# Attention's probability-value products as two column halves of 64 tokens, with the second g spread in front of them

## The edit

Each head's product is made as two, for tokens 0 to 63 and 64 to 127: 64 columns of `pmat` as the stationary operand, and the result goes to partitions 0 to 63 or 64 to 127 of the same bank. The moving operand is the same for both. The second g spread is issued ahead of all products of the unit, and no longer between the even and the odd heads (in unit 1 it stays behind them).

```diff
+                if not last and u != 1:
+                    spread_g(i, r + 1, 1)
                 for s in range(2):
                     pe.wait_ge(p_done, 8 * i + (2 * r + s + 1))
                     for h in range(s, HEADS, 2):
-                        if h == 1 and not last and u != 1:
-                            spread_g(i, r + 1, 1)
-                        mm = pe.matmul(ps_in[:, h * V1:(h + 1) * V1], pmat[:, h, :], v41[j][:, h, :], start=True, stop=True)
+                        for t in range(2):
+
+                            rows = slice(t * HALF, (t + 1) * HALF)
+                            mm = pe.matmul(ps_in[rows, h * V1:(h + 1) * V1], pmat[:, h, rows], v41[j][:, h, :],
+                                           start=True, stop=True)
                 mm.then_inc(in_ready, 1)
```

## What the kernel has to compute

```python
batch, n_heads, seq, head_dim = (2, 8, 768, 40)
for t in range(S):
    m_new = np.maximum(f_gate[:, :, t] + m, i_gate[:, :, t])
    f_stab = np.exp(f_gate[:, :, t] + m - m_new)
    i_stab = np.exp(i_gate[:, :, t] - m_new)
    m = m_new
    C = f_stab[:, :, None, None] * C + i_stab[:, :, None, None] * np.einsum('bhd,bhe->bhde', vt, kt)
    n = f_stab[:, :, None] * n + i_stab[:, :, None] * kt
    h_tilde = np.einsum('bhde,bhe->bhd', C, qt)
    nq = np.einsum('bhd,bhd->bh', n, qt)[:, :, None]
    denom = np.maximum(np.abs(nq), 1.0)
    o = 1.0 / (1.0 + np.exp(-o_gate[:, :, t]))
    y[:, :, t] = o * h_tilde / denom
```

## Baseline

| | us |
|---|---|
| median of 3 runs | 599.28 |
| lowest, highest run | 596.26, 1157.31 |
| span of the profiled execution | 609.6 |
| TensorE busy in that span | 596.7 (98%) |
| VectorE, ScalarE, GpSimd busy | 306.2, 215.0, 199.4 |
| probability-value products in the trace (line 539) | 192 records, from 19.4 to 90.2 us |

### Profiler output for the unedited kernel

How to read it: one execution, slowest core, us unless ns; L and a number is a source line. 1 busy time by engine, 2 the same in 40 slices (tenths; PEclk the granted TensorE clock), 3 DMA queues, 4 the chain that set the end, 5 groups by cost and what they waited for, 6 DMA issues and landing times.

```text
span 609.6 us, 10939 instructions
## 1 busy us (share of the span) xinstructions
PE 596.7 (98%) x4081; PEld 587.4 (96%) x4081; DVE 306.2 (50%) x700; ACT 215.0 (35%) x469; POOL 199.4 (33%) x221
## 2 busy tenths in 40 slices
PE   9999999999999999999999999999999998999996
PEld 9999998999999999999999999999989998899996
DVE  8455876223323322332332335876644498965472
ACT  6424575213312311321331231231305385646341
POOL 4243648111101101101110110242241567775461
PEclk9657999999999999999999999999989998999999
DMA  8743653981011011101101100111124657664400
GB/s 234 182 127 110 183 206 122 360 331 48 0 47 48 4 43 47 47 1 47 47 0 47 47 13 37 48 52 75 48 73 136 227 161 247 230 235 161 144 16 16
DMA packets 21699, 64.78 MB, mean 106 GB/s; under 512 B 3354, under 2 KB 11267, under 8 KB 21536
## 3 DMA queue, kind: packets, MB, share of 16 engines
q1 hardware_dynamic: 19744, 60.24, 30.9%
q0 software_dynamic: 1920, 4.07, 1.8%
HBM read 53.42 MB, written 13.01 MB: 109 GB/s over the span
## 4 chain that ended last, share of the span: by engine, by line
PE 87%; ACT 3%; DVE 3%; DMA 2%; issue 2%; POOL 1%; SPq 0%; POOLq 0%; DVEq 0%; ACTq 0%
PE bank L583 27%; PE bank L598 9%; PE bank L600 9%; PE bank L599 9%; PE bank L586 4%; PE bank L585 4%; PE bank L539 4%; PE bank L755 3%; PE bank L754 3%; PE bank L753 3%; PE bank L493 2%; PE bank L670 2%; PE bank L482 2%; PE bank L527 2%; PE bank L519 1%
## 5 line engine op out<-in xcount | busy, mean ns | idle before, releaser
L877 ACT ACTIVATE h_hi<-bank 128x384 fp32r<-128x384 f32 x192 | 94.7, 493 | 304.9 <-PE bank L586 304.9
L1336 DVE SCALAR_TENSOR_TENSOR h_lo<-bank,h_hi 128x384 fp32r<-128x384 f32 x192 | 105.8, 556 | 113.8 <-ACT h_hi L877 113.2
L990 POOL TENSOR_TENSOR w_lo_odd<-stage,w_hi_odd 128x512 fp32r<-128x512 f32 x24 | 31.3, 1303 | 147.0 <-DVE w_hi_odd L1286 119.6
L990 POOL TENSOR_TENSOR w_lo_even<-stage,w_hi_even 128x512 fp32r<-128x512 f32 x24 | 32.3, 1345 | 119.0 <-DVE w_hi_even L1286 105.4
L583 PE MATMUL bank<-xt_hi,w_hi_even 128*128 (+2 forms) x192 | 64.7, 337 | 3.2 <-DVE h_lo L1336 2.1
L583 PE MATMUL bank<-xt_hi,w_hi_odd 128*128 128x384 f32 (+2 forms) x192 | 63.2, 329 | 1.3 <-DVE h_lo L1336 1.3
L583 PE MATMUL bank<-xt_hi,w_lo_even 128*128 (+2 forms) x192 | 63.1, 329 | 0.0
L583 PE MATMUL bank<-xt_lo,w_hi_even 128*128 (+2 forms) x192 | 63.1, 329 | 0.0
L583 PE MATMUL bank<-xt_lo,w_hi_odd 128*128 128x384 f32 (+2 forms) x192 | 61.8, 322 | 0.0
L583 PE MATMUL bank<-xt_hi,w_lo_odd 128*128 128x384 f32 (+2 forms) x192 | 61.8, 322 | 0.0
L1345 DVE SCALAR_TENSOR_TENSOR acc<-bank,prob,acc 128x320 f32 (+1 forms) x36 | 19.9, 552 | 81.6 <-PE bank L600 81.6
(11 more groups left out here) (213 smaller groups left out, 1392.2 us busy)
## 6 DMA issues: line engine op xcount, KB each, us to landing
stage<-w_moe SPq DMA_DIRECT2D x48, 704.0 KB, 4.1
kvq<-kvq_tok SPq DMA_DIRECT2D x10, 516.0 KB, 4.6
slot_rows<-empty_row SPq DMA_DIRECT2D x1, 4632.0 KB, 23.2
x_slot<-slot_rows SPq DMA_DIRECT2D x24, 193.0 KB, 4.2
qk_pair<-qk_pair_t SPq DMA_DIRECT2D x24, 192.0 KB, 3.5
sig<-o_tok SPq DMA_DIRECT2D x4, 480.0 KB, 5.0
out<-empty_row SPq DMA_DIRECT2D x2, 960.0 KB, 19.7
wg_rows<-w_gate_rows SPq DMA_DIRECT2D x1, 1280.0 KB, 9.6
```

The costliest lines, as they stand in the source:

```text
L877: act.activation(h_hi[:, f, :], ps_h[f % 3][:, 0:BLOCK], ACT.Relu).then_inc(h_hi_done, 1)
L990: return pool.tensor_tensor(w1_lo[w][:, :, cols], raw1[:, 0:2, :], w1_hi[w][:, 0:2, cols].bitcast(F32), ALU.subtract)
L1336: dve.scalar_tensor_tensor(h_lo[:, f, :], ps_h[f % 3][:, 0:BLOCK], 0.0, h_hi[:, f, :].bitcast(F32), ALU.max, ALU.subtract).then_inc(h_done, 1)
```

## Timing with the edit

The kernel needs nearly the same time, 0.3% less.

| | before | after |
|---|---|---|
| median of 20 runs, us | 599.22 | 595.40 |
| lowest, highest run, us | 595.88, 1157.31 | 593.59, 597.34 |
| ratio, 95% interval | | 0.997 [0.9956, 0.9984] |
| span of the profiled execution, us | 609.6 | 595.4 |
| its mean granted clock | 0.964 | 0.987 |

The kernel became 0.3% faster, about 2 us: the ratio compares only executions within 1.5% of the fastest of the same kernel, and so leaves out the slow ones of before (one of 1157.31 us, five from 605 to 609 us). The two profiled executions are 14.2 us apart, and that isn't the worth of the change: the one of before has a long stretch at the low clock in attention. So the two are compared unit by unit, and not by their spans.

The account below looks back on a forecast made before the run. The prediction took TensorE to bound attention. It weighed -6 us (0.45), 0 (0.25) and +9 us (0.3), leaned slightly to overlap with near -2 us from 599.3, and forecast 597.5 us, range 590 to 608.

Parts of the forecast that it names:

- TensorE bounds attention, so what the products gain is on the path: Attention: TensorE is busy 6.00 of 6 us in 62 to 68 us, so the products' gain or loss is on the path.
- Counting the first 4.7 units nearly double for their low clock: Attention: 4.7 units mostly at the low clock count nearly double; with 7.3 at the high one, some 16.5 full-clock units.
- A record may take some 40 ns if the halves overlap, 51 if they don't, 68 if the count of instructions bounds it: Probability products, 1.64 us a unit before: 40 ns gives 0.36 us less, 51 ns no change, 68 ns 0.54 us more.
- The rival that each instruction costs as much as one of the scores (68 ns): Probability products: a record can't go below the scores' 68 ns; 2.18 us a unit, +9 us in all; chance 0.3.
- The moved spread hardly waits: Second g spread in attention: exponentials take 1.5 us, state products and transposes between last 1.63 us, so it hardly waits.
- VectorE's work off the path: Attention: VectorE gets its decays earlier through the moved spread, which is off the path; no size given.
- 0.45 for -6 us, 0.25 for 0, 0.3 for +9: Probability products: halves side by side, -6 us; loads one after another at half cost, 0; 68 ns a record, +9 us.
- the case that came true, overlap: Probability products: column halves work side by side, some 40 ns a record, 0.36 us less a unit, -6 us; chance 0.45.
- the count of units: Attention: 7.3 units at the high clock and 4.7 counted nearly double make some 16.5 full-clock units.

## Review

### Why the prediction was right, and where its steps were not

**The main cause.** As two column halves, a unit's probability-value products take 1.06 us of TensorE at the high clock (2.4 GHz) and no longer 1.64 us, and TensorE bounds attention, so a steady unit (one of 12 chunks of 128 tokens) falls from 5.09 to 4.59 us. Units 0 to 2 don't pass this on; unit 3 and those behind it do. In two executions with a high clock throughout attention, one with whole products everywhere and one with halves from unit 4 on, TensorE starts the state product of unit 3 at the same time (32.91 and 32.99 us) and the first expert product at 75.8 and 71.9 us: 4.0 us, for the eight units. With halves in units 4 to 11 alone the kernel had a ratio of 0.9928 [0.9894, 0.9962] to the one before, with halves in units 0 to 3 alone 1.0018 [0.9985, 1.0052]. The last number doesn't say that the early units give nothing: that kernel's execution reached the first expert product at 74.7 us, 1.1 us earlier than with whole products, and then took 523.7 us to the end, the longest of all. With halves everywhere the nine units from 3 on should give about 4.5 us (9 x 0.5, an estimate); the measured 0.3% is about 2 us. The profiles show 2 us or so lost again behind attention, and why is only in part shown.

**"TensorE bounds attention, so what the products gain is on the path": right from unit 3's products on, wrong before.** The unit 3 state product starts at 32.91 us with whole products and at 32.91 us with halves too (in the kernel that makes all first halves of a group of heads and then all second ones, also at the high clock): there TensorE waits for VectorE's sum (`total`), 0.25 us with whole products and 0.82 us with halves. In both chains that sum stands behind GpSimd's `osc` and VectorE's `x_tok`. What units 0 to 2 save is spent in that wait. The profile of before couldn't show it, because its low clock there made TensorE the slowest. Counting the first 4.7 units nearly double for their low clock was the wrong step: at the high clock three of them return nothing, and the changed kernel was at the low clock for only about 3 us at a time.

**"A record may take some 40 ns if the halves overlap, 51 if they don't, 68 if the count of instructions bounds it": the first was right and still too careful.** It takes 33 ns. The rival that each instruction costs as much as one of the scores (68 ns) fell. Where neighbouring products use the same side a record takes 43 ns, so about half of the gain needs the two sides in turn. The Trainium skill, "TensorEngine Tiling (Array Packing)", Key Properties, says that different tiles can load weights and multiply in parallel; the 33 against 43 ns agree. That a half of one side alone costs less than the 51 ns of a halved load was not explained here.

**"The moved spread hardly waits": wrong at both ends of attention, right between.** In unit 0 and in unit 10 fewer products stand between the two spreads, and TensorE waited for the exponentials: with the spread moved alone unit 10 took 4.96 us, not 4.42. That kernel was slower in all, 1.0078 [1.0049, 1.0106]. At equal clock it was 1.2 us slower, which is about what units 0 and 10 lost; the larger part goes with a lower clock in its executions, which the runs don't explain. With the halves the moved spread saves 0.32 us a unit against its old place, by two changes of the array's division fewer, but 0.15 us of this return as a wait before the state product (0.63 to 0.78 us), for VectorE's `total`: VectorE is then busy 5.84 of 6 us, so it is close to being the next limit. The prediction called VectorE's work off the path. By the total, the halves with the spread left in its old place (596.08 us, ratio 0.9964 [0.9941, 0.9987]) were as good as both.

**What the prediction didn't have: the part behind attention isn't constant.** From the first expert product to the end it took 518.9 to 519.7 us in five profiles and 519.8 to 523.7 us in the five that have a pause of TensorE, 0.7 to 1.3 us, in a run of products that wait for nothing. A block that never runs, put ahead of that place, took the pause away from the changed kernel and gave one to the kernel before, which then was 2.3 us slower in executions of equal clock. The kernel with halves from unit 4 on has no pause either. So the pause goes with the position of the code and not with the halves, by one profile of each kernel; that the engine stops there to fetch instructions is my reading of it and not shown. The Trainium skill, "Runtime: NRT & Kernel Launch", Instruction fetch mechanics, says that a taken branch to a place outside the pages at hand waits for a fetch; the routed experts are a loop with branches. The count of packets that the queue of instructions moved doesn't tell the kernels apart: 25 in the changed kernel with the pause, and 25 with the skipped block and without it. Taking the pause away from the changed kernel brought no more than 0.3 us at equal clock, from two sets of executions, which is within the spread, so how much of the lost gain it explains stays open. The granted clock behind attention differs too and wasn't tested: in the execution of 523.7 us it was 0.91 from 340 to 380 us behind the first expert product, where the other nine had 0.96 or 1.00.

**The clock.** The change also narrowed the range: 593.59 to 597.34 us, where of 75 executions of the kernel before, in the sets beside the experiments, 24 were above 600 us. In 66 executions of the five kernels that have halves in units 0 to 3 (the changed one, the one with the spread in its old place, the one with one side at a time, the one with halves in these units alone, the one with the skipped block) the mean clock was never below 0.987; where those units had whole products it was below 0.986 in 23 of 75 (the kernel before), 2 of 12 (halves from unit 4 on), 5 of 12 (the kernel before with the skipped block) and 8 of 12 (spread moved alone). Hence the medians differ by 3.8 us and the ratio says only 0.3%. Why the clock rises sooner there is not shown: in the changed kernel it rose twice in a stretch with halves (0.50 in 18 to 20 us, 0.90 in 20 to 22; 0.64 in 36 to 38, 1.00 behind), but it also rose in stretches with whole products.

**The number.** That -2 us was forecast and about -2 us measured is luck in good part. The prediction's own weights (0.45 for -6 us, 0.25 for 0, 0.3 for +9) have a mean of 0, so -2 was a lean and not worked out; and the case that came true, overlap, stood at -6 us. A gain in a steady unit that was larger than expected (0.50 against 0.36 us) met fewer units than counted (9 of the high clock, not 16.5) and a longer part behind. The way and the overlap were right; the count of units was not.

### What to carry to other kernels

Where a product's stationary operand is wide and its moving one narrow (41 columns here), divide it into two column halves and alternate the sides: 33 ns a record in turn, 43 ns one side after the other, 102 ns whole. Before multiplying a gain by a number of repetitions, look at a repetition from the start at the same clock: the first three here hung on other engines, and only the profile of an execution at the high clock showed it. A few us between two kernels can come from where their code lies, so compare the untouched stages as well, by their own durations.

### What the runs showed of the hardware

- Two column halves in turn: 33 ns a record at 2.4 GHz for 64 stationary and 41 moving float32 columns; whole, 102 to 107 ns for 128 (1.71 us / 16 in one piece).
- A whole-array product between two groups of column halves cost 0.32 us a unit more than ahead of them.
- With a skipped block of 124 instructions ahead on TensorE the kernel before had a pause of 1.3 us in code behind it, and with one of 130 the changed kernel had none where it had one of 0.93 us (one profile of each).
- The granted clock stood at 0.50 for about 20 and 30 us in two executions of the kernel before and for about 3 us at a time in one of the changed kernel, though TensorE was busy the whole time in each.
